# Two chunks' inverse levels interleaved, four slots for the inverse's tiles, in a delta-rule, token-mixing and MLP kernel

### What is the reference?

```python
B, H, S, D = 4, 8, 768, 48
k_n = k / (norm(k, axis=-1) + 1e-6)
state = zeros((B, H, D, D))
for t in range(S):                      # the delta rule
    y[:, :, t] = q[:, :, t] @ state
    v_old = k_n[:, :, t] @ state
    state += beta[:, :, t] * outer(k_n[:, :, t], v[:, :, t] - v_old)
x = y as [B, S, 384]
theta = x @ w_theta
u = x + w_tok_r @ (x * cos(theta)) + w_tok_i @ (x * sin(theta))   # mix of tokens
x = u + relu(u @ w_ch)
xn = (x - mean(x)) / sqrt(var(x) + 1e-6) * g_ln
return x + relu(xn @ w_ch1) @ w_ch2
```

### What was edited?

The tiles of the inverse get four slots (W = 4) in place of three. On every engine the order of work inside a turn is new: levels 0 and 1 of chunk g + 3 stand between levels 2 to 4 of chunk g + 2, and norms and loads of keys begin one turn earlier (FIRST = -6). Semaphore counts for levels are looked up in a table of this order. The T eviction of level 2 is done by DVE with an addition, and not by ACT behind an identity product. The first solution is put in PSUM by an identity product, the correction is added on top, and DVE multiplies the sum by beta straight from PSUM; before, DVE added the two to `u_t` and POOL multiplied. Two small operations on the norms go from DVE to POOL. Products with the parts of the state are split by part (high, low). The maximum of v is taken with two batch buffers in place of four. The diff, cut to its core and with eight columns of indentation taken off:

```diff
-    RING = 3
+    RING, W = 3, 4
...
+FIRST, LAST = -6, STEPS - 1
+
+def queries(n):
+
+    return max(n, 0) - (max(n, 0) + NCH - 1) // NCH
+
+def in_turn(order):
+
+    counts = {}
+    for g in range(FIRST, LAST):
+        for lv, ahead in order:
+            if 0 <= g + ahead < STEPS:
+                counts[g + ahead, lv] = len(counts) + 1
+    return counts
+
+z_turn = in_turn(((5, 1), (2, 2), (3, 2), (0, 3), (4, 2), (1, 3)))
+t_turn = in_turn(((1, 2), (2, 2), (3, 2), (0, 3), (4, 2)))
+tt_turn = in_turn(((1, 2), (5, 1), (2, 2), (3, 2), (0, 3), (4, 2)))
...
-T_BY_SCALAR = (2, 4)
+T_BY_SCALAR = (4,)
+TT_BY_VECTOR = ()
...
     def level_z(b, o, lv):
-        i = o % RING
+        n = b * NCH + o
         if lv == 0:
             wait(pe, t1_sb, b, NCH, o + 1)
             wait(pe, ahi_ok, b, 2 * NCH, 2 * o + 2)
         else:
-            wait_t(b, o, lv)
-        wait(pe, z_sb, b, 6 * NCH, 6 * o + lv)
-        dst, src = compact(bank_z, lv), first_half(tri[i], lv)
+            pe.wait_ge(t_sb, t_turn[n, lv - 1])
+        due(pe, z_sb, z_turn[n, lv] - 1)
+        dst, src = compact(bank_z, lv), first_half(tri[n % W], lv)
...
+    def query_state(b, c):
+
+        if c == 0:
+            return
+        wait(pe, y_ok, b, NCH, c)
+        wait(pe, slo_ok, b, NCH - 1, c)
+        for h in range(H):
+            for k, x in enumerate((s_hi, s_lo)):
+                y = mm(head(bank_y, h), stk[(b * NCH + c) % W][:, 2, h, :], head(x, h), start=(h + k == 0),
+                       stop=False)
+        y.then_inc(qs_mm, 1)
...
+    def first_in_bank(b, c):
+        wait(pe, u1_ok, b, NCH, c + 1)
+        mm(bank_r[1][:, 0:HD], ident16[:, :], u1_16[:, :], start=True, stop=False)
...
     def correction(b, c):
         wait(pe, d_ok, b, NCH, c + 1)
         for h in range(H):
-            x = mm(head(bank_r[1], h), trit[c % RING][:, h, :], head(d16, h),
-                   start=(h == 0), stop=(h == H - 1))
+            x = mm(head(bank_r[1], h), trit[(b * NCH + c) % W][:, h, :], head(d16, h),
+                   start=False, stop=(h == H - 1))
         x.then_inc(u2_mm, 1)
...
     def emit(g):
+        do(gram, g + 3, 0)
         do(level_z, g + 1, 5)
-        solve(new_state, g)
-        do(level_z, g + 2, 0)
-        do(transposes, g + 3, 1)
+        do(level_t, g + 2, 1)
+        do(level_tt, g + 2, 1)
+        solve(outputs, g)
+        solve(from_state, g + 1)
         do(level_tt, g + 1, 5)
-        do(transposes, g + 3, 0)
-        do(level_t, g + 2, 0)
-        do(level_tt, g + 2, 0)
-        solve(from_state, g + 1, 0, bank_r[0])
-        do(level_z, g + 2, 1)
-        solve(outputs, g)
-        do(level_t, g + 2, 1)
+        do(level_z, g + 2, 2)
+        do(gram, g + 3, 2)
+        do(gram, g + 3, 3)
+        do(level_t, g + 2, 2)
         solve(first_solution, g + 1)
-        do(transpose_q, g + 3)
-        do(level_tt, g + 2, 1)
-        do(level_z, g + 2, 2)
+        do(level_tt, g + 2, 2)
+        do(t1_transpose, g + 3)
+        do(level_z, g + 2, 3)
         solve(residual, g + 1)
-        do(gram, g + 3, 0)
-        do(level_t, g + 2, 2)
-        solve(correction, g + 1)
-        do(gram, g + 3, 1)
-        do(level_tt, g + 2, 2)
-        do(level_z, g + 2, 3)
-        do(gram, g + 3, 3)
+        do(transposes, g + 4, 0)
+        solve(first_in_bank, g + 1)
         do(level_t, g + 2, 3)
         do(level_tt, g + 2, 3)
+        do(level_z, g + 3, 0)
+        do(transposes, g + 4, 1)
+        solve(correction, g + 1)
+        do(transpose_q, g + 4)
         do(level_z, g + 2, 4)
-        do(gram, g + 3, 2)
-        solve(from_state, g + 1, 2, bank_y)
+        do(level_t, g + 3, 0)
+        do(level_tt, g + 3, 0)
+        solve(query_state, g + 1)
+        solve(new_state_hi, g + 1)
         do(level_t, g + 2, 4)
+        do(level_z, g + 3, 1)
         do(level_tt, g + 2, 4)
-        do(t1_transpose, g + 3)
+        solve(new_state_lo, g + 1)
+        do(gram, g + 4, 1)
...
     def norm(b, o):
 
         i = o % NCH
-        wait(dve, sqrt_ok, b, NCH, o + 1)
         wait(dve, knq_ok, b, NCH, o)
-        wait(dve, maxq_ok, b, NCH, o + 1)
-        v.tensor_scalar(norms[i][:, 0:H], norms[i][:, 0:H], 1e-6 / KS, None, ALU.add).then_inc(norm_ok, 1)
-        v.tensor_scalar(norms[i][:, H:2 * H], norms[i][:, 2 * H:2 * H + 1].to_broadcast([P, H]), TINY, 1.0 / KS,
-                        ALU.max, ALU.mult).then_inc(norm_ok, 1)
-        wait(dve, norm_ok, b, 3 * NCH, 3 * o + 2)
-        v.reciprocal(rnorms[:, :], norms[i][:, 0:2 * H]).then_inc(norm_ok, 1)
+        wait(dve, norm_ok, b, 2 * NCH, 2 * o + 2)
+        v.reciprocal(rnorms[:, :], norms[i][:, 0:2 * H]).then_inc(rnorm_ok, 1)
...
     def solution(b, c):
         wait(dve, u2_mm, b, NCH, c + 1)
-        v.tensor_tensor(u_t[:, :], bank_r[1][:, 0:HD], u1_16[:, :], ALU.add).then_inc(u_ok, 1)
+        wait(dve, ublo_ok, b, NCH, c)
+        wait(dve, y_mm, b, NCH, c)
+        v.tensor_tensor(ub_t[:, :].rearrange("p (h d) -> p h d", h=H),
+                        bank_r[1][:, 0:HD].rearrange("p (h d) -> p h d", h=H), bc(beta[:, b * NCH + c, :], H, D),
+                        ALU.mult).then_inc(ub_ok, 1)
...
     def emit(g):
+        solve(state_sum, g)
+        do(masked, g + 3, 0)
+        do(masked, g + 3, 1)
+        do(norm, g + 5)
         do(z_evict, g + 1, 5)
-        solve(state_sum, g)
-        do(z_evict, g + 2, 0)
-        do(t_evict, g + 2, 0)
-        do(sums, g + 5)
+        do(t_evict, g + 2, 1)
         solve(right_side, g + 1)
-        do(z_evict, g + 2, 1)
-        do(t_evict, g + 2, 1)
-        do(stack_q, g + 3)
         do(z_evict, g + 2, 2)
+        do(masked, g + 3, 2)
+        do(t_evict, g + 2, 2)
+        do(masked, g + 3, 3)
+        do(z_evict, g + 2, 3)
         solve(residual_of, g + 1)
-        do(masked, g + 3, 0)
+        do(t_evict, g + 2, 3)
+        do(z_evict, g + 3, 0)
         solve(solution, g + 1)
-        do(masked, g + 3, 1)
-        do(z_evict, g + 2, 3)
-        do(t_evict, g + 2, 3)
-        do(largest_q, g + 5)
         do(z_evict, g + 2, 4)
-        do(masked, g + 3, 2)
-        do(norm, g + 5)
-        do(masked, g + 3, 3)
+        do(t_evict, g + 3, 0)
+        do(sums, g + 6)
+        do(stack_q, g + 4)
+        do(z_evict, g + 3, 1)
+        do(largest_q, g + 6)
...
+        do(natural_hi, g + 4)
+        solve(state_hi, g)
+        do(a_hi, g + 3, 0)
+        do(a_hi, g + 3, 1)
+        do(tt_evict, g + 2, 1)
+        do(second_hi, g + 4)
         do(y_scale, g)
-        do(t1, g + 2)
-        do(tt_evict, g + 1, 4)
-        solve(state_hi, g)
         do(tt_evict, g + 1, 5)
-        do(stack, g + 3, 0)
-        do(square_root, g + 5)
-        do(tt_evict, g + 2, 0)
         solve(right_hi, g + 1)
-        do(stack, g + 3, 1)
+        solve(y_out, g)
         solve(u1, g + 1)
-        solve(y_out, g)
-        do(tt_evict, g + 2, 1)
-        do(t_evict, g + 2, 2)
-        do(a_hi, g + 3, 0)
         do(tt_evict, g + 2, 2)
-        do(a_hi, g + 3, 1)
+        do(t1, g + 3)
+        do(stack, g + 4, 0)
+        do(tt_evict, g + 2, 3)
+        do(stack, g + 4, 1)
         solve(ub_high, g + 1)
-        do(tt1_even, g + 3)
-        do(tt_evict, g + 2, 3)
-        do(natural_hi, g + 4)
-        do(second_hi, g + 4)
+        do(tt_evict, g + 3, 0)
+        do(tt1_even, g + 4)
         do(t_evict, g + 2, 4)
+        do(square_root, g + 6)
+        do(tt_evict, g + 2, 4)
...
+    def k_scale(b, o):
+        wait(pool, sqrt_ok, b, NCH, o + 1)
+        x = norms[o % NCH][:, 0:H]
+        g_.tensor_scalar(x, x, 1e-6 / KS, None, ALU.add).then_inc(norm_ok, 1)
+
+    def q_scale(b, o):
+        wait(pool, maxq_ok, b, NCH, o + 1)
+        x = norms[o % NCH]
+        g_.tensor_scalar(x[:, H:2 * H], x[:, 2 * H:2 * H + 1].to_broadcast([P, H]), TINY, 1.0 / KS, ALU.max, ALU.mult)\
+            .then_inc(norm_ok, 1)
...
-        do(natural_lo, g + 3)
-        do(squares, g + 5)
+        do(k_scale, g + 5)
+        do(squares, g + 6)
+        do(q_scale, g + 5)
         solve(state_lo, g)
-        do(scaled_v, g + 1)
-        do(a_lo, g + 2, 0)
-        do(a_lo, g + 2, 1)
-        do(beta_masks, g + 3)
-        do(scaled, g + 4)
-        solve(times_beta, g + 1)
         do(tt1_pairs, g + 3)
         do(tt1, g + 3)
+        do(natural_lo, g + 4)
+        if g > -2:
+            do(scaled_v, g + 2)
+        do(a_lo, g + 3, 0)
+        do(a_lo, g + 3, 1)
+        do(scaled, g + 5)
         solve(ub_low, g + 1)
+        do(beta_masks, g + 4)
```

More of the change, by code:

```diff
@@ L105, in delta_mix_mlp @@
         end_a("z_early")
-        ahi, alo, wq, tri, trit, stk = ([None] * RING for _ in range(6))
-        i_last = (NCH - 1) % RING
+        ahi, alo, wq, tri, trit, stk = ([None] * W for _ in range(6))
+        i_last = (STEPS - 1) % W
         def inverse_buffers(i):
@@ L130, in delta_mix_mlp @@
         end_a("z")
-        for i in range(RING):
+        for i in range(W):
             tri[i] = sba(f"tri{i}", [P, H, P], F16)
@@ L135, in delta_mix_mlp @@
```

(182 more changed lines are left out.)

29 lines of the change are left out of this document (14 added, 15 removed).

### Where does the old version spend its time?

How to read it: one execution, slowest core, us unless ns; L and a number is a source line. 1 busy time by engine, 2 the same in 40 slices (tenths; PEclk the granted TensorE clock), 3 DMA queues, 4 the chain that set the end, 5 groups by cost and what they waited for, 6 DMA issues and landing times.

```text
span 1030.6 us, 26048 instructions
## 1 busy us (share of the span) xinstructions
PE 917.1 (89%) x10579; PEld 859.8 (83%) x10579; DVE 612.6 (59%) x965; ACT 489.9 (48%) x865; POOL 515.2 (50%) x436
## 2 busy tenths in 40 slices
PE   2688988998898899679989889898999999999998
PEld 2477877877787787569979889798899999999998
DVE  5777878787878877488671935815523423333331
ACT  3478778776877777464331423314322222222320
POOL 4578897987888786365442523423212222222210
PEclk9999999999999999879999999999999999999999
DMA  9001212122111113124010020116011011010000
GB/s 297 21 26 56 62 35 64 33 64 60 37 55 43 48 33 111 42 78 135 2 64 28 15 76 0 60 56 207 8 39 47 8 38 34 19 38 19 34 17 24
DMA packets 36529, 54.99 MB, mean 53 GB/s; under 512 B 6096, under 2 KB 32976, under 8 KB 36432
## 3 DMA queue, kind: packets, MB, share of 16 engines
q1 hardware_dynamic: 36432, 53.59, 16.3%
HBM read 39.42 MB, written 14.16 MB: 52 GB/s over the span
## 4 chain that ended last, share of the span: by engine, by line
PE 67%; DVE 22%; issue 7%; ACT 3%; DMA 0%; DVEq 0%; POOL 0%; SPq 0%; ACTq 0%; POOLq 0%
PE bank L800 15%; PE bank L802 14%; PE bank L801 14%; DVE zt L1041 3%; PE bank L742 3%; PE bank L664 3%; PE bank L646 3%; DVE r L1188 3%; DVE wq L1034 2%; DVE norms L1013 2%; DVE tri L1047 2%; PE bank L678 2%; PE bank L676 2%; DVE wk L1031 2%; PE bank L615 1%
## 5 line engine op out<-in xcount | busy, mean ns | idle before, releaser
L1622 ACT ACTIVATE h_hi<-bank 128x384 fp32r<-128x384 f32 x96 | 47.2, 492 | 148.6 <-PE bank L802 148.5
L1313 DVE SCALAR_TENSOR_TENSOR h_lo<-bank,h_hi 128x384 fp32r<-128x384 f32 x96 | 53.2, 557 | 93.4 <-ACT h_hi L1622 93.4
L1041 DVE TENSOR_TENSOR zt<-bank,const 128x512 f16<-128x512 f32 x144 | 99.1, 688 | 10.7 <-PE bank L646 7.8
L800 PE MATMUL bank<-xn_hi,w_hi 128*128 128x384 f32 x288 | 96.3, 335 | 3.9 <-issue 2.6
L800 PE MATMUL bank<-wtok,z 128*128 128x384 f32 x288 | 97.8, 340 | 1.4 <-ACT y_t L1417 1.4
L1364 ACT ACTIVATE trit<-bank 128x512 f16<-128x512 f32 x144 | 87.2, 606 | 24.5 <-PE bank L678 24.3
L801 PE MATMUL bank<-wtok,z 128*128 128x384 f32 x288 | 96.8, 336 | 0.0
L802 PE MATMUL bank<-wtok,z 128*128 128x384 f32 x288 | 96.8, 336 | 0.0
L802 PE MATMUL bank<-h_hi,w_lo 128*128 128x384 f32 x288 | 96.3, 334 | 0.0
L800 PE MATMUL bank<-h_hi,w_hi 128*128 128x384 f32 x288 | 96.3, 334 | 0.0
L801 PE MATMUL bank<-h_lo,w_hi 128*128 128x384 f32 x288 | 96.2, 334 | 0.0
(11 more groups left out here) (170 smaller groups left out, 2806.9 us busy)
## 6 DMA issues: line engine op xcount, KB each, us to landing
kq<-k_tokens SPq DMA_DIRECT2D x24, 192.0 KB, 2.5
kq<-q_tokens SPq DMA_DIRECT2D x24, 192.0 KB, 3.4
vall<-v_tokens SPq DMA_DIRECT2D x4, 1152.0 KB, 10.2
vraw<-v_tokens SPq DMA_DIRECT2D x24, 192.0 KB, 3.5
x_attention<-y_t SPq DMA_DIRECT2D x24, 192.0 KB, 3.4
xn<-x_attention SPq DMA_DIRECT2D x4, 1152.0 KB, 5.8
x_second<-ut SPq DMA_DIRECT2D x24, 192.0 KB, 1.9
x<-x_second SPq DMA_DIRECT2D x8, 576.0 KB, 4.0
```

The lines of the kernel that those rows point to most:

```text
L800: mm(dst, ah, bh, start=(start and k == 0), stop=False)
L1041: v.tensor_tensor(first_half(zt[lv], lv), compact(bank_z, lv), mask, ALU.mult).then_inc(z_sb, 1)
L1313: v.scalar_tensor_tensor(h_lo[:, f, :], banks[2 + f % 3][:, 0:TB], 0.0, h_hi[:, f, :].bitcast(F32), ALU.max, ALU.subtract).then_inc(hlo_ok, 1)
L1622: a_.activation(h_hi[:, f, :], banks[2 + f % 3][:, 0:TB], ACT.Relu).then_inc(hhi_ok, 1)
```

### How long did it take before?

| | |
|---|---|
| median of 3 runs | 1034.47 us (1032.68 to 1034.68) |
| profiled execution, its own time | 1032.37 us |
| its span | 1030.6 us |
| PE busy | 917.1 us (89%) |
| DVE busy | 612.6 us (59%) |
| ACT busy | 489.9 us (48%) |
| POOL busy | 515.2 us (50%) |
| mean granted PE clock | 0.983 |

### What happened to the run time?

Faster: a run takes 4.8% less time than it did.

The changed kernel takes 983.2 us (977.51 to 987.59) against 1033.58 us (1029.88 to 1034.68), four executions of each: a ratio of 0.9515, 95% interval 0.9457 to 0.9573, 50 us less. The prediction of 1010 us (994 to 1028) had the sign but half the size.

The account below looks back on a forecast made before the run. PE was taken to bound the loop, with a floor near 14.3 us in a 16.13 us turn. Winning 1.1 us in each of 22 turns gives 24 us off 1034, other terms about zero: 1010 us, range 994 to 1028.

Parts of the forecast that it names:

- which engine and which wait: Delta-rule loop: PE is fullest; most idle stands ahead of level products awaiting DVE evictions, 13.8 us in 15 turns.
- the size of the gain per turn: Loop turn of 16.13 us: about 60% of PE's 1.8 us idle time won, 1.1 us a turn.
- the floor stays near 14.3 us, set by PE: Loop turn: no engine's work shrinks much, so PE's 14.3 us busy time stays the floor, POOL close behind.
- 1.8 us of idle time per turn is what can be won: Loop turn: PE's idle time, 1.8 us of 16.13 us, is all the change can win.
- about 60% of PE's idle time to be won: Loop turn: 1.1 us won, as three engines in fixed order, each near 13 to 14 us, won't mesh perfectly.
- 22 x 1.1 = 24 us: Whole loop: 22 turns, each 1.1 us shorter, make the kernel 24 us faster.
- what the product with beta is worth: Loop turn: the product leaves POOL, 0.83 us less work there, in exchange for two tiny operations.
- The fill: Before the loop: one more turn ahead, counted with the halved loads of v as zero, give or take 3 us.
- TensorE's identity products: Loop turn: PE loses one identity product and gains another, about even.
- The rest of the kernel: Outside the loop, after about 430 us: keeps its time.
- this 0.91 us: Loop turn: the first of two norm operations leaving DVE lies on the serial chain and takes 0.91 us.

### Why was the prediction too small?

**The main cause.** The kernel got 50 us faster because an ordinary turn of the delta-rule loop, one chunk, fell from 16.13 to 13.83 us. Two parts of the change are needed for it. The interleaved order with four slots, without the three local changes (the product with beta, level 2 of T, the norms), took the kernel from 1033.6 to 1006.7 us; the product with beta moved from GpSimd to VectorE's read of PSUM took it on to 980.3 us. The two remaining parts (level 2 of T evicted by VectorE, small norm operations on GpSimd) add nothing to that in the kernel's time: the whole change takes 983.2 us. Without the new order the three local changes bring no gain, 1041.0 us against 1033.7: TensorE's waits in 240 us of the loop then come to 27.0 us against 22.9, and those for T's evictions by VectorE to 18.9 us against 5.4.

**Right: which engine and which wait.** The forecast was that TensorE is the fullest engine, that most of its idle time stood ahead of level products waiting for VectorE, and that a second chunk's levels would fill it. In 240 us of the loop, the idle time ahead of the first product of each level (Z) went from 13.8 us to none.

**Wrong, the step that failed: the size of the gain per turn.** The forecast took 60% of 1.8 us, 1.1 us a turn, and 2.30 us came. The term was too small in two ways: the floor below (0.50 us a turn), and the share of the idle time that can be won (0.7 us a turn).

**The floor: "the floor stays near 14.3 us, set by PE" and "1.8 us of idle time per turn is what can be won".** The 14.3 us were TensorE's busy time per turn, read as work. The same 321 products of an ordinary turn take 13.83 us when nothing waits. Here is a stretch of the timeline of the kernel before (start us, us, engine, line and operation, and in brackets the idle time):

```profile
209.11 0.41 PE L664 MATMUL bank<-zt,trit 128*128 128x64 f16 x8
209.35 0.38 PE L676 MATMUL bank<-trit,ident 128*128 128x512 f16 x1
209.57 0.40 PE L678 MATMUL bank<-trit,zt 128*128 128x64 f16 x8
210.30 0.41 PE L646 MATMUL bank<-tri,ahi 128*128 128x64 f16 x8 [0.34 <-DVE tri L1047]
```

and of the changed kernel:

```profile
207.65 0.40 PE L673 MATMUL bank<-tri,ahi 128*128 128x64 f16 x8
207.88 0.40 PE L694 MATMUL bank<-zt,trit 128*128 128x64 f16 x8
208.12 0.39 PE L706 MATMUL bank<-trit,ident 128*128 128x512 f16 x1
208.35 0.40 PE L708 MATMUL bank<-trit,zt 128*128 128x64 f16 x8
```

A group of eight shows as 0.40 us, but the next one starts 0.23 us after it. So 0.17 us of each group is the tail of its last product, over which the next group can run. Where the next group must wait for an eviction of this one's result, the tail is no work and is still shown as busy: from 209.57 to 210.30 only 0.34 us are called idle, and 0.73 - 0.23 = 0.50 us are lost. With 50 waits of TensorE in 240 us, a little over three a turn, 0.17 us each come to about 0.5 us a turn. That is how 2.30 us of slack a turn looked like 1.80. One product of 64 columns shows as 193 ns. The Trainium skill, page "TensorE: Matmul & The Clock Gate", section "Single matmul latency", has (398 + N) / 2.4 ns for one bf16 product at the full clock; the estimate from it for N = 64 is 192.5 ns, and the trace agrees. Doubling the key transposes, 22 us of work, showed from the other side that TensorE's work is the bound now and wasn't before: 9 us more in the kernel before, 20 us more in the changed one.

**The share: "about 60% of PE's idle time to be won", since three full engines don't mesh.** They do here: in the loop after TensorE waits 2.1 us in 240, with GpSimd busy 48.81 of 50 us beside it. Of the slack in a turn all is gone in an ordinary turn. The term 22 x 1.1 = 24 us measured 52.3 us over the loop.

**Missed: what the product with beta is worth.** It was counted as GpSimd work of 0.83 us against "two tiny operations", on an engine that isn't the bound. It lay on the state's path: with the new order and the product left on GpSimd, TensorE waited 16.3 us in 240 us for the high part of the solution, a turn took 15.18 us, and the kernel took 1006.7 us against 980.3 us. With the product moved one place ahead in GpSimd's queue the kernel took 1000.3 us.

**Small terms.** The fill, counted as zero give or take 3 us, got 3.0 us longer: the last two maxima of v, 4.93 us together, now stand right ahead of the first solution, and TensorE waits 5.5 us for them where it waited 2.7. TensorE's identity products did come out even. The rest of the kernel kept its time within 1.8 us.

### What carries over to other kernels?

Busy time of TensorE is not its work: where small groups each wait for the eviction of the last, take the distance between starts of groups that don't wait (here 0.23 us, not the 0.40 us shown) and sum that for the floor. Two independent chains in one fixed order can bring it to that floor, but then the next serial path sets the turn: look for the step of it that stands in the fullest other engine's queue, here a 0.83 us product, worth 26 us with its handover once the levels were interleaved. And judge small moves of work in the order they are meant for: the three local ones brought nothing in the old order (1041.0 us against 1033.7), and in the new one the product with beta was about half of the gain.

### What did the hardware show beyond what was expected?

An operation on the norms, 8 elements in each partition, took 908 ns on VectorE before and 238 ns in a run with the new order that kept it on VectorE. The timelines show when it ends. Before, VectorE and then GpSimd:

```profile
228.09 0.91 DVE L1013 TENSOR_SCALAR norms<-norms 128x8 f32<-128x8 f32 x1
```

```profile
228.06 0.90 POOL L1734 TENSOR_TENSOR ub_lo<-ub_t,ub_hi 128x384 f16<-128x384 f32 x1
```

and with the new order:

```profile
209.78 0.25 DVE L1058 TENSOR_SCALAR norms<-norms 128x8 f32<-128x8 f32 x1
```

```profile
209.10 0.91 POOL L1756 TENSOR_TENSOR s_lo<-state,s_hi 64x384 f16<-64x384 f32 x1
```

Both times it ends within 0.05 us of the GpSimd operation that ran beside it (229.00 and 228.96; 210.03 and 210.01). Its length is the rest of that operation, and not its own work. Where no GpSimd operation runs beside it, it takes 161 ns, the least of the three times in this row of the run with the new order (ns, least, median and most):

```profile
L1058 DVE TENSOR_SCALAR norms<-norms x4: 161/253/255, 209.8 to 255.1; 128x8 f32<-128x8 f32 x4
```

The Trainium skill, page "GPSIMD Engine Reference", section "Specifications", says that GpSimd's SBUF interfaces are shared with VectorE, with contention for VectorE instructions in a 2-port perf mode or with two SBUF inputs; the trace shows the delay, not which of VectorE's modes ran. The forecast took this 0.91 us as work on the chain, which moving it to GpSimd takes away. With the norms on VectorE, the new order and the product with beta from PSUM the kernel takes the same time (980.3 us), so the move wasn't where the gain lay. The new order had already cut the operation from 0.91 to about 0.25 us by setting it beside the end of another GpSimd operation; how much of the order's 27 us that is wasn't tried.
